# The experts' first layer as products of split operands, rows stationary and 512 columns moving

**Profiler page.** The page is one execution under the profiler, slowest core; times in us unless marked ns, Lnnn a source line. Parts: engine busy times, 40 slices in busy tenths (PEclk is TensorE's granted clock), DMA queues, the critical chain, the costliest instruction groups (busy, mean ns, idle before and its releaser), DMA issues.

```text
span 810.2 us, 16171 instructions
## 1 busy us (share of the span) xinstructions
PE 779.6 (96%) x5947; PEld 671.0 (83%) x5948; DVE 431.5 (53%) x819; ACT 246.9 (30%) x617; POOL 205.6 (25%) x227
## 2 busy tenths in 40 slices
PE   7899999988899999999999999999999999999997
PEld 4677777765698989898698899999999989999996
DVE  4788888888562442264646444353444543544442
ACT  4666666664333132333211121121121112112111
POOL 6454555530121510151688500010010000000000
PEclk9999999999999999999999999999999999999999
DMA  6588775463396571594332110020020002001001
GB/s 133 143 219 218 226 218 161 131 203 78 97 326 242 178 246 39 184 325 177 92 104 78 33 59 0 0 78 0 0 77 0 0 0 78 0 0 39 1 1 39
DMA packets 89464, 85.54 MB, mean 106 GB/s; under 512 B 63056, under 2 KB 64208, under 8 KB 88912
## 3 DMA queue, kind: packets, MB, share of 16 engines
q1 hardware_dynamic: 80768, 57.03, 23.4%
q0 software_dynamic: 4208, 14.95, 6.5%
q10 hardware_dynamic: 4448, 13.01, 4.4%
HBM read 64.78 MB, written 20.19 MB: 105 GB/s over the span
## 4 chain that ended last, share of the span: by engine, by line
PE 84%; DVE 9%; issue 2%; DMA 1%; DVEq 1%; SPq 1%; ACT 1%; POOL 0%; ACTq 0%; POOLq 0%
PE bank L1004 24%; PE bank L1015 24%; PE bank L951 11%; PE bank L965 9%; PE bank L813 5%; PE bank L738 4%; DVE p_t L1291 2%; PE bank L778 2%; PE bank L772 2%; DVE neg_max L1271 2%; PE bank L822 1%; DVE neg_max L1268 1%; PE bank L990 1%; PE bank L938 1%; DVEq L1317 1%
## 5 line engine op out<-in xcount | busy, mean ns | idle before, releaser
L1580 DVE TENSOR_SCALAR g_sb<-bank,alpha_sb 128x384 f32<-128x384 f32 x96 | 59.3, 618 | 212.4 <-PE bank L1004 212.1
L1226 ACT CAST g_hi<-g_sb 128x384 fp32r<-128x384 f32 x96 | 49.4, 515 | 319.8 <-DVE g_sb L1582 319.8
L1004 PE MATMUL bank<-u_hi,wi_lo 128*128 128x384 f32 x384 | 129.5, 337 | 0.0
L1004 PE MATMUL bank<-u_hi,wi_hi 128*128 128x384 f32 x384 | 129.3, 337 | 0.1
L1004 PE MATMUL bank<-u_lo,wi_hi 128*128 128x384 f32 x384 | 128.9, 336 | 0.0
L1015 PE MATMUL bank<-wo_lo,g_hi 128*128 128x512 f32 x285 | 112.6, 395 | 0.0
L1015 PE MATMUL bank<-wo_hi,g_hi 128*128 128x512 f32 x285 | 111.7, 392 | 0.7 <-DVE g_lo L1586 0.6
L1015 PE MATMUL bank<-wo_hi,g_lo 128*128 128x512 f32 x285 | 112.3, 394 | 0.0
L951 PEld LDWEIGHTS bank<-rows_t,w_sb 128*128 128x128 f32 x832 | 94.8, 192 | 2.9 <-DVE rows_t L1495 1.8
L951 PE MATMUL bank<-rows_t,w_sb 128*128 128x128 f32 x832 | 95.1, 275 | 1.6 <-DVE rows_t L1495 1.6
L1112 ACT ACTIVATE p_sb<-bank,neg_max 128x128 f32<-128x128 f32 (+2 forms) x144 | 78.2, 553 | 58.2 <-DVE neg_max L1271 34.7
(11 more groups left out here) (201 smaller groups left out, 1201.2 us busy)
## 6 DMA issues: line engine op xcount, KB each, us to landing
w_sb<-in_moe_w_dram ACTq DMA_DIRECT2D x6, 2048.0 KB, 8.0
w_sb<-in_moe_w_dram SPq DMA_DIRECT2D x6, 2048.0 KB, 10.3
w_sb<-in_moe_w_dram SPq DMA_DIRECT2D x16, 512.0 KB, 4.8
y_slots<-zeros SPq DMA_DIRECT2D x14, 512.0 KB, 6.1
v_nat<-in_v_dram SPq DMA_DIRECT2D x32, 128.0 KB, 2.4
y_out<-in_moe_w_out_dram POOLq DMA_DIRECT2D x16, 256.0 KB, 2.9
out_dram<-y_out SPq DMA_DIRECT2D x16, 256.0 KB, 2.7
qk_nat<-in_q_dram SPq DMA_DIRECT2D x30, 128.0 KB, 3.7
```

Of the source, the lines that this page charges most:

```text
L1004: last = pe.matmul(dst, w[:, j, P * f:P * f + P], u[:, j, :], start=z == 0, stop=z == len(terms) - 1)
L1226: act.copy(g_hi[:, f % GB, :], g_sb[:, f % 2, :]).then_inc(g_hi_done, 1)
L1580: dve.tensor_scalar(g, a, 0.0, alpha_sb[:, f:f + 1], ALU.min, ALU.mult).then_inc(neg_done, 1)
```

**Old kernel.**

| what | us or share |
|---|---|
| median of three runs | 812.35 (812.05 to 814.53) |
| the profiled execution's own time | 812.04 |
| its span in the profile | 810.2 |
| PE (TensorE, matmul) busy | 779.6 (96%) |
| PEld (TensorE, weight load) busy | 671.0 (83%) |
| DVE (VectorE) busy | 431.5 (53%) |
| ACT (ScalarE) busy | 246.9 (30%) |
| POOL (GpSimd) busy | 205.6 (25%) |
| granted TensorE clock, share of full speed | 0.995 |
| first layer of the experts on the chain of waits | 11.5% |
| second layer of the experts on the chain of waits | 9.0% |

**Task.**

```python
def _moe_ref(x, w_skip, w_gate, w1, w2):      # x: 2304 x 512, w1: 8 x 512 x 1024, w2: 8 x 1024 x 512
    do_compute = x @ w_skip > 0
    xc = x[do_compute]
    logits = xc @ w_gate
    e_idx = np.argmax(logits, axis=1)
    ...
    for e in range(8):
        mask = e_idx == e
        h = np.maximum(xc[mask] @ w1[e], 0.0)
        y[mask] = gate_w[mask, None] * (h @ w2[e])
    out[do_compute] = xc + y

def _moe2_ref(x, w_in, w_out, alpha):
    h = x @ w_in
    return (np.maximum(h, 0.0) + alpha * np.minimum(h, 0.0)) @ w_out
```

**Modification.** The first layer now holds the turned rows stationary, split into rows_hi and rows_lo, and moves 512 columns of w1, split into w1_hi and w1_lo: three products for each of four blocks of the contraction and each half of the hidden columns. GpSimd rounds w1 and VectorE takes the rest (for expert 0 GpSimd does both). The hidden rows come out unturned; ScalarE applies the relu into h_sb, TensorE turns them by `halves_turned`, the two halves of the array each turning 64 rows, and ScalarE and VectorE split the turned blocks. The rows are turned by the same function. The copy of the result out of PSUM moves from VectorE to ScalarE. The two w1_hi buffers lie over the first sixteen tiles of x_tok; these are read back from x_all, eight tiles after the issue of the wi_raw load and eight after the last tile's store.

```diff
+        X_AT = sb.at
         x_tok = sb("x_tok", [P, T_TILES, D], F32)
+        W1_ROWS = KD * F // D
+        w1_hi = [Region(X_AT + 4 * KD * F * z, sb.at)(f"w1_hi{z}", [P, KD, F], F32R) for z in range(2)]
...
+        w1_lo = Region(W_AT, sb.at)("w1_lo", [P, 2, KD, F], F32R)
...
-        HIDDEN = [bank[0], bank[1], bank[2], bank[5]]
+        HIDDEN = [bank[1], bank[2]]
+        HF, HH = KF // 2, F // 2
...
+        def hidden_t(c):
+            at = HALF * HF * c
+            return halves(score_banks[1])[:, :, at:at + HALF * HF].rearrange("p r (f c) -> p r f c", c=HALF)
...
# SyncE
+            def x_again(z):
+                at = W1_ROWS * z
+                sp.dma_start(x_tok[:, at:at + W1_ROWS, :],
+                             x_all[at * P:(at + W1_ROWS) * P, :].rearrange("(t p) d -> p t d", p=P)).then_inc(x_back[z], 16)
+
             sp.dma_start(wi_raw[:],
                          w_in.rearrange("(t p) f -> p t f", p=P)[:, LATE:, :]).then_inc(wi_late, 16)
+            x_again(0)
             tiles(E - 1)
+            x_again(1)
...
# GpSimd
+            def w1_rounded(e):
+                par, n = e % 2, e // 2
+                half = KD // 2
+                for z in range(2):
+                    if z == 0:
+                        pool.wait_ge(w1_loaded[par], 16 * KD + 16 * n)
+                    elif n:
+                        pool.wait_ge(w1_second[par], 16 * n)
+                    pool.tensor_tensor(w1_hi[par][:, half * z:half * z + half], w1_sb[:, par, half * z:half * z + half],
+                                       zero_c[:].unsqueeze(2).to_broadcast([P, half, F]), ALU.add).then_inc(w1_hi_done, 1)
+
+            pool.wait_ge(first_saved, 16 * W1_ROWS)
+            w1_rounded(0)
+            pool.wait_ge(w1_hi_done, 2)
+            for z in range(2):
+                pool.tensor_tensor(w1_lo[:, 0, :, HH * z:HH * z + HH], w1_sb[:, 0, :, HH * z:HH * z + HH],
+                                   w1_hi[0][:, :, HH * z:HH * z + HH].bitcast(F32), ALU.subtract).then_inc(w1_split, 1)
...
+                if e + 1 < E:
+                    w1_rounded(e + 1)
                 tiles(e)
...
# TensorE
                 for j in range(KD):
-                    last = pe.transpose(ROWS_BANK[:, P * j:P * j + P], src[:, P * j:P * j + P], ident[:])
+                    last = halves_turned(ring_banks, HALF * j, src[:, P * j:P * j + P])
                 last.then_inc(rows_tr, 1)
+
+            def hidden_turned(z):
+                for f in range(HF * z, HF * z + HF):
+                    last = halves_turned(score_banks[1], HALF * f, h_sb[:, P * f:P * f + P])
+                last.then_inc(h_tr, 1)
...
-                    for c in range(4):
-                        for z in range(KF // 4):
-                            f = c * (KF // 4) + z
-                            for j in range(KD):
-                                last = pe.matmul(HIDDEN[c][:, P * z:P * z + P], w1_sb[:, par, j, P * f:P * f + P],
-                                                 rows_t[:, j, :], start=j == 0, stop=j == KD - 1)
+                    for c in range(2):
+                        terms = [(x, w, j) for x, w in ((rows_hi, w1_hi[par]), (rows_lo, w1_hi[par]), (rows_hi, w1_lo[:, par]))
+                                 for j in range(KD)]
+                        for z, (x, w, j) in enumerate(terms):
+                            if z == 2 * KD:
+                                pe.wait_ge(w1_split, 4 * e2 + 2 * par + 1 + c)
+                            if c and z == len(terms) // 2:
+                                pe.wait_ge(h_evac, 2 * g + 1)
+                            if c and z == len(terms) - 1:
+                                pe.wait_ge(rows_copied, g + 1)
+                            last = pe.matmul(HIDDEN[c][:, :], x[:, j, :], w[:, j, HH * c:HH * c + HH],
+                                             start=z == 0, stop=z == len(terms) - 1)
+                            if c and z == len(terms) // 2:
+                                hidden_turned(0)
                         last.then_inc(h_done, 1)
                     rows_transposes(g + 1)
...
+                        if f == 1:
+                            pe.wait_ge(h_evac, 2 * g + 2)
...
+                            if f == 1 and z == 1:
+                                hidden_turned(1)
...
# ScalarE
                 with act.Fori(lo, hi) as g:
+                    y_out_of(g)
+                    relu(g, 0)
                     rows_copy(g + 1)
...
+                    h_rounded(g, 0)
+                    relu(g, 1)
+                    rows_rounded(g + 1)
+                    h_rounded(g, 1)
...
# VectorE
                 with dve.Fori(lo, hi) as g:
...
+                    h_rest(g, 0)
+                    rows_rest(g + 1)
+                    h_rest(g, 1)
+
+            def w1_rest(par, e):
+                dve.wait_ge(w1_hi_done, 2 * e + 2)
+                for z in range(2):
+                    cols = slice(HH * z, HH * z + HH)
+                    dve.tensor_tensor(w1_lo[:, par, :, cols], w1_sb[:, par, :, cols], w1_hi[par][:, :, cols].bitcast(F32), ALU.subtract
+                                      ).then_inc(w1_split, 1)
...
                     tiles(2 * e2 + par)
+                    w1_rest(1 - par, 2 * e2 + par + 1)
                     w2_rest(1 - par, 2 * e2 + par + 1, False)
                     w2_rest(1 - par, 2 * e2 + par + 1, True)
...
+            dve.wait_ge(x_back[0], 16)
             first_row(0)
```

More of the change, by code:

```diff
@@ L194, in program @@
         rows = sb("rows", [P, D], F32)
-        rows_t = sb("rows_t", [P, KD, P], F32)
+        rows_hi = sb("rows_hi", [P, KD, P], F32R)
+        rows_lo = sb("rows_lo", [P, KD, P], F32R)
+        h_sb = sb("h_sb", [P, F], F32)
         h_hi = sb("h_hi", [P, KF, P], F32R)
@@ L217, in program @@
         x_saved = sem("x_saved")
+        first_saved = sem("first_saved")
+        x_back = [sem("x_back0"), sem("x_back1")]
+        w1_second = [sem("w1_second0"), sem("w1_second1")]
+        w1_hi_done = sem("w1_hi_done")
+        w1_split = sem("w1_split")
+        rows_hi_done = sem("rows_hi_done")
+        h_tr = sem("h_tr")
+        h_hi_done = sem("h_hi_done")
+        experts_done = sem("experts_done")
         counting_done = sem("counting_done")
@@ L314, in program @@
         RING = [bank[0], bank[7]]
-        ROWS_BANK = bank[7]
         O_MAIN, O_TAIL = bank[5], bank[6]
@@ L388, in program @@
         assert ZERO_TILES * (PAIRS - 2) == SLOT_TILES
-        SAVED = 16 * ((B - 1) * FULL + B - 1 + 4)
+        SAVED = 16 * ((B - 1) * FULL - W1_ROWS + B - 1 + 4)
         FIRST_BANKS = {"q": bank[7], "k": bank[0], "tails": bank[3]}
@@ L454, in zero_tiles, with save_tile @@
                 sp.dma_start(dst, zeros[:].unsqueeze(1).to_broadcast([P, ZERO_TILES, D])).then_inc(y_zeroed, 16)
-            def save_tile(t):
+            def save_tile(t, first):
                 sp.wait_ge(x_done, 2 * HP * (t // FULL + 1))
@@ L462, in save_tile @@
                     src = x_tok[:, bass.ds(t, 1), :].rearrange("p a d -> p (a d)")
-                sp.dma_start(x_all[bass.ds(t * P, P), :], src).then_inc(x_saved, 16)
+                sp.dma_start(x_all[bass.ds(t * P, P), :], src).then_inc(first_saved if first else x_saved, 16)
             def save_tail(b, lo, hi):
@@ L499, in rest_step @@
                 zero_tiles(n)
-                save_tile(n - 2 * KD - 1)
+                save_tile(n - 2 * KD - 1, True)
             for e in range(2):
@@ L512, in _ @@
             for t in range(PAIRS - 2 * KD - 3, (B - 1) * FULL):
-                save_tile(t)
+                save_tile(t, t < W1_ROWS)
             for b in range(B - 1):
@@ L933, in rows_transposes @@
                     pe.wait_ge(rows_loaded, 16)
-                else:
-                    pe.wait_ge(rows_copied, g)
                 src = rows_in if isinstance(g, int) else rows
                 for j in range(KD):
-                    last = pe.transpose(ROWS_BANK[:, P * j:P * j + P], src[:, P * j:P * j + P], ident[:])
+                    last = halves_turned(ring_banks, HALF * j, src[:, P * j:P * j + P])
                 last.then_inc(rows_tr, 1)
+            def hidden_turned(z):
+                for f in range(HF * z, HF * z + HF):
+                    last = halves_turned(score_banks[1], HALF * f, h_sb[:, P * f:P * f + P])
+                last.then_inc(h_tr, 1)
             def tiles(e, par, e2):
@@ L944, in tiles @@
                 with pe.Fori(lo, hi) as g:
-                    pe.wait_ge(w1_loaded[par], 16 * e2 + 16 * KD)
+                    pe.wait_ge(w1_hi_done, 4 * e2 + 2 * par + 2)
                     pe.wait_ge(rows_evac, g + 1)
-                    for c in range(4):
-                        for z in range(KF // 4):
-                            f = c * (KF // 4) + z
-                            for j in range(KD):
-                                last = pe.matmul(HIDDEN[c][:, P * z:P * z + P], w1_sb[:, par, j, P * f:P * f + P],
```

(55 more changed lines are left out.)

**Effect.** Change in run time: +7.1%.

The changed kernel took 871.39 us (median of five runs, 862.43 to 874.45) against 812.05 us of the kernel before, a ratio of 1.071 (95% interval 1.068 to 1.075): slower by 7%. The profiled execution was the fastest of the five, 862.43 us with a span of 860.4 us.

A forecast was written before the change was run, and what follows sets the result against it. TensorE was taken to bound the expert stage, thirteen tiles without idle time. 812.35 us, less 9 for the tiles, plus about 4 for the first tile's hop, waiting and reading x back, gave about 807 us, range 801 to 813 us.

The forecast's parts named there:

- 1 to 2 us of waiting in all: Before the last expert, GpSimd rounds w1 and prepares w_in; VectorE has 4.5 us more to subtract: 1 to 2 us waiting.
- The forecast's own way to slower: 4 MB hold the last store 6 us; late weight splits make each one-tile expert wait 1.5 us: about 815 us; chance 0.14.
- twelve and a half microseconds a tile: Expert tile: 5.62 + 0.76 + 0.38 + 5.62 = 12.4 us, perhaps 12.5 with switches between forms; 0.7 us less a tile.
- The turns: Per expert tile, sixteen half-array turns of the hidden tile, 0.76 us, and eight of the rows, 0.38 us; 48 ns each.
- the extra hop through ScalarE: In the first tile, one more hop, ScalarE before VectorE, costs 0.6 us.
- just in time: Before the last expert, GpSimd's rounding, two passes of 3.60 us, also preparing w_in, was to come just in time.
- Reading x back: After the experts, two 2 MB loads beside the last store and first gather make these and the first u row 1 to 3 us later.

The follow-up runs named there:

- a variant whose last store took 3.68 us and whose first gather took 5.99 us: Changed kernel with GpSimd filling w1_hi twice with zeros per half instead of rounding w1, x still read back; 837.19 us.
- another pair: Changed kernel with all of GpSimd's reading passes of the stretch as fills: 822.16 us with x read back, 817.22 us without.

**Why the prediction was wrong.**

I predicted 807 us and the kernel took 871.4 us against 812.1 us. The direction was wrong.

**The main cause: GpSimd's new passes over w1 shut VectorE out.** The forecast counted GpSimd's two rounding passes (3.60 us each) and VectorE's subtractions (2.29 us each) as if both kept their durations when they meet, and allowed 1 to 2 us of waiting in all, before the last expert. They don't run together. In the changed kernel a subtraction that started 0.06 us after two passes of 7.16 us took 9.26 us, and two of them took 12.2 us beside the passes on w_in; the subtraction of w2, 2.28 to 2.29 us in every one of sixteen cases before, had a median of 5.68 us. The remainder of the hidden tile stands behind them in VectorE's order, so TensorE waited 33.7 us for it. Adding passes of this size to the kernel before, with nobody reading their result, made it 23 us slower (836.1 against 812.9 us), with 13.4 us of new waits for that remainder and 5.5 us for rows that GpSimd gathered late. In the changed kernel, fills (which read nothing) of about the same duration in place of all of GpSimd's reading passes in this stretch took 49 us away (871.4 to 822.2 us), with VectorE's work unchanged; TensorE then waited for that remainder only in the last tile. It isn't VectorE's load: giving it the rounding as well, 2.4 us more for each expert, made the changed kernel 27 us faster (844.0 us). The forecast's own way to slower named late weight splits, at 1.5 us for an expert of one tile; here seven waits of 2.7 to 10.3 us came of this collision, which it did not name.

The Trainium skill, SBUF — State Buffer, section "SBUF: two separate sides", states this rule: VectorE and GpSimd share a port pair as an exclusive lock held for a whole instruction, and VectorE needs it with two SBUF inputs "only against a GpSimd op that reads SBUF". By that rule the traces agree: 9.26 us for one subtraction beside reading passes, 4.49 us for two subtractions beside fills. The trace of the kernel before could have warned. GpSimd's copy of one column of tokens, 0.18 us at its shortest, took 1.88 us where VectorE was subtracting, and ended with it:

```profile
264.05 4.48 DVE L1516 TENSOR_TENSOR w_lo<-w_sb,w_hi 128x2048 fp32r<-128x2048 f32 x2
266.70 1.88 POOL L643 COPY tile_tokens<-token_i 128x1 uint32 x1 [2.63 <-DMA rows_in<-x_all,tile_tokens]
```

And GpSimd's pass on w_in, the one long pass of that stretch, had stood idle for 4.6 us until VectorE's remainder of w2 had ended, by a wait of the program. The new passes over w1 had no such order with the subtractions.

**Behind most waits the clock was lower.** After TensorE had stood for 5.84 us its products came every 0.43 us instead of every 0.23 us for 3 us: the granted clock was 0.50 there, the lower of the two levels, 1.2 GHz, and 1.00, 2.4 GHz, soon behind. That tile took 20.4 us, 7.4 us over a clean one for a wait of 5.8. The three waits of 2.85 us were followed by the same, at the first product or 0.6 to 1.5 us later; that of 2.72 us was not (1.00 over the whole tile). In the profiled execution the experts took 213.2 us: 168.7 for thirteen clean tiles (12.98 us each, as where nothing meets), 33.6 of waits for the remainder, and some 11 that are mostly these slow products. The forecast had no term for them. No run held the waits and changed the clock, so that the waits cause it is read from this order of events alone.

**A tile gained 0.22 us, not 0.7 us.** The step "twelve and a half microseconds a tile" was mis-sized. The tile takes 12.98 us against 13.20 us, 2.9 us over thirteen tiles instead of 9. The turns cost what was forecast: three groups of eight, 0.39 to 0.40 us each. But the products don't run at 0.234 us each around them. Four products behind a turn took 1.12 us instead of 0.94, five took 1.36 instead of 1.17, twenty took 4.88 instead of 4.68, and only the nineteen that follow other products took their 4.43 us. Three breaks of 0.19 us make 0.57 us, what was missing from 12.4; the forecast allowed 0.1. In the kernel before, the 24 products behind four turns on the whole array took 5.61 us, 0.234 us each, with no such break. What the break behind half-array turns is was not tested.

**Ahead of the first tile it was 3.4 us, not 0.6 us.** The forecast saw the extra hop through ScalarE. It didn't see GpSimd's remainder of the first expert's w1 (two passes, 9.0 us), which lay in time over the end of attention: two VectorE sums of 128x90 with both operands in SBUF took 6.03 us instead of 0.54 us, on the path to the routing. With fills in that place the first product started at 210.1 to 210.8, against 210.2 before.

**GpSimd's queue before the last expert was not "just in time".** The forecast had the right place, with 1 to 2 us of waiting. With fills everywhere and x not read back, the last tile lost 7.4 us: 1.5 us ahead of it waiting for w1, 3.0 us in its first layer and 2.9 us of slow products (granted clock 0.50) in its second, at the end of 25 us of GpSimd's work in a row. That sum of GpSimd's queue was not made. In the changed kernel itself this doesn't show as a wait of its own: the last tile began without one, since TensorE was already late by then.

**Reading x back cost 5 us, not 1 to 3 us.** The mechanism was right. In a variant whose last store took 3.68 us and whose first gather took 5.99 us, leaving the two loads of 2 MB out brought these to 2.04 and 4.38 us; the way to the dense layer fell to 14.06 us, with 14.05 us before the change, and the kernel by 5.7 us (837.2 to 831.5 us), in another pair by 4.9 us.

Put together: the changed kernel without GpSimd's reads and without the read back takes 817.2 us. From 812.1, less 2.9 for the tiles, plus 7.4 at the last tile and 1.65 of low clock in the first, come 818.3 us (the profiled execution of that variant took 818.5). Its ten runs spread over 7 us, so these terms are those of one execution. The read back adds 4.9 and GpSimd's reads add 49.2, with all that hangs on them (the waits, the clock, the 3.4 us ahead of the first tile, GpSimd's own passes at 4.70 instead of 3.60 us): 871.4 us. These last two are differences between runs, so they close the sum by themselves and don't test it.

**What to carry to other kernels.**

Work put on an "idle" GpSimd isn't free where VectorE works from SBUF at the same time: lay the two out in time as one resource, or give the pass to an engine for which it is no rival, and look first whether the kernel already orders the two by a wait, and whether a small GpSimd instruction sometimes takes ten times its usual length. An instruction that is shut out counts as busy in the profile, not as idle: here VectorE's remainder of w2 rose from 36.0 to 74.5 us busy with the same count. A product of 512 columns is priced by its neighbours too: count the breaks between products and turns, 0.19 us each here, before a gain of half a microsecond a tile is believed. Where a stage has items of unequal length, add up the queue of each helper for the shortest ones in a row; the average share (34% of GpSimd here) says nothing of it.

**What the runs showed of the hardware.**

- The shutting out goes by where the operands are. VectorE's subtraction with one operand in PSUM and one in SBUF (h_lo) took 677 to 694 ns in all 26 cases after the change, also at 288.97 us inside two GpSimd passes that ran from 282.47 us for 10.04 us; with both operands in SBUF a subtraction of 2.28 us took up to 9.26 us.
- It works both ways, and for a copy as well. GpSimd's pass took up to 5.67 us instead of 3.60 us, and its copy of one column of tokens 2.26 us instead of 0.18 us. The issue of its row gather, 0.98 us elsewhere, took 2.2 to 2.3 us in each case in which it met VectorE's subtractions, before the change (at 359.68 us) and after. In the kernel with the rounding on VectorE, two copies from SBUF to SBUF took 6.74 us beside a GpSimd pass and 2.35 us where none ran.
- A GpSimd fill (1.81 us for 128x2048) did not delay the subtractions of VectorE: 4.49 us for two beside fills and elsewhere, and 2.28 to 2.29 us in all sixteen remainders of w2 where every GpSimd pass of the stretch was a fill.
- TensorE's products came every 0.43 us instead of 0.23 us behind idle times of 2.85, 5.84 and 5.64 us, at a granted clock of 0.50, and at 1.00 again 3 to 5 us later; behind an idle time of 2.72 us they did not.
- Products of 512 columns behind eight half-array turns lost 0.19 us each time (4 in 1.12 us, 5 in 1.36, 20 in 4.88, at 0.234 us each otherwise).
